# Attention's chunk steps with contractions over 128 rows instead of 96

## The chip, the core and the metric

The kernel runs on one core of a Trainium2 chip. A core has a matrix engine (TensorE, "PE" in the rows, its weight loads "PEld"), a vector engine (VectorE, "DVE"), a scalar engine (ScalarE, "ACT"), GpSimd ("POOL"), and SyncE, whose queue ("SPq") issues most of the transfers. The metric is the device time of one execution in microseconds (us), as the median of several runs.

A matmul on TensorE is a load of the stationary operand and then a stream of the moving operand. Both operands have the contraction index on the partitions (rows) of the on-chip memory. "96*96" in a row of the trace is contraction rows by stationary columns of one matmul.

## The reference, cut to what matters

```python
def _attn_ref(q, k, v, a_re, a_im):          # B, H, S, D = 4, 8, 768, 48
    mag = np.sqrt(a_re * a_re + a_im * a_im)
    scale = np.minimum(mag, 0.999) / (mag + 1e-06)
    ...
    for t in range(S):
        new_re = ar * S_re - ai * S_im
        new_im = ar * S_im + ai * S_re
        S_re, S_im = (new_re + outer(k[t], v[t]), new_im)
        y[:, :, t] = q[t] @ S_re
# then two mixture-of-experts layers on the 3072 x 384 result:
x = _moe_ref(x=x, ...)       # 8 experts of 384 x 1024 and 1024 x 384, one per token
return _moe2_ref(x=x, ...)   # the same sizes, two experts per token
```

The first stage is a linear attention whose state, a complex 48 x 48 matrix per head, decays by a complex factor per channel and time step. The two layers behind it send each token through one and then two of eight experts.

## The kernel before

Attention cuts the 768 time steps into 8 chunks of C = 96. The decays are turned into running products inside each chunk (the scan), q and k are scaled by them, and a chunk then needs only matmuls. The complex numbers of 48 channels lie side by side, so that W2 = 2 x 48 = 96 rows hold one head's q or k.

The four batches are done in two units of UB = 2 batches (`for u in range(NU)`). A unit has three parts:

- **The scan.** 48 links of four small VectorE and GpSimd operations each (L302 to L306), after eight normalisations of the decays (L496 to L513). The first unit does this ahead of everything. The second unit's share runs inside the first unit's chunk steps: one normalisation in each of the steps 1 to 8 (`norms_at`), seven links in each of the steps 9 to 15 (`links_at`).
- **Staging.** 16 slices of q and k are scaled and transposed by TensorE (L641, 128 rows), and ScalarE writes them to `QT` and `KT`, 96 rows x 128 x 96.
- **16 chunk steps** (STEPS = 8 chunks x 2 batches, the batches taking turns). In step n TensorE does, in this order: the scores of step n+1 (L656, eight heads, `KT` by `QT`); the outputs of step n (L672, `V` by `P`, and L673, `Z` by `QT`, eight heads each); the state contribution of step n (L683, `KN` by `V`, result in `W`, not in the last two steps); the transposes of the outputs of step n-1 (L693) and their router logits (L700), which contract over 112 rows.

Around it stand, in each step: VectorE masks the scores (L574, writes `P`), adds the old state to `W` (L584, `X`), and turns the state by the chunk's decay (L592 and L598, `Z`); before L592 the two halves of `X` are swapped by two transfers (L234, L235). SyncE issues everything in one order: `V` of step n+1, the rows of x of step n-2, the swap of step n (it waits for L584), then `KN` of step n+1 (L242). `KN` is a single buffer of 288 KB. Behind it come loads for later: the decays, q and k of the second unit in the first one, and three experts' weights (L742) in steps 1 to 3 of the second one. Each expert's load waits until the one ahead of it has landed, with everything behind it in the queue waiting too.

`V`, `P`, `KN`, `QT`, `KT` and `Z` all have 96 rows, so L656, L672, L673 and L683 contract over 96 rows. After the attention come the two expert layers. Each begins with a router part whose matmul L988 contracts over 96 rows in the first layer and over 128 in the second; the experts' matmuls (L1011, L1027) contract over 128.

Of the kernel before, what the change touches and what calls it, by code (L numbers as in the profile page):

```python
# [34 lines left out]
def attention_phase(nc, q, k, v, a_re, a_im, w_gate, x_dram, k_dram, L, WL, s_exp, experts):  # L35
# [24 lines left out]
    with ExitStack() as ctx:  # L60
# [6 lines left out]
        def sem(name):  # L67
            return ctx.enter_context(nc.semaphore(name))
# [2 lines left out]
        E = room[:, 0:2 * C * D].rearrange("p (x c d) -> p x c d", x=2, d=D)  # L71
        Q = room[:, 2 * C * D:3 * C * D].rearrange("p (c d) -> p c d", d=D)
        K = room[:, 3 * C * D:4 * C * D].rearrange("p (c d) -> p c d", d=D)
        QT = sb("QT", [W2, 128, C])
        KT = sb("KT", [W2, 128, C])
        stage = sb("stage", [128, 2, 2, STJ, W2])
        sq = sb("sq", [128, 2, 2, STJ, D])
        scan_t = sb("scan_t", [128, 2, 2, 2, D])
# [14 lines left out]

        YT = [room_sq[:, 2 * DM:2 * DM + HP * C].rearrange("p (h c) -> p h c", c=C),
              GT_room[:].rearrange("p a b -> p (a b)")[:, 0:HP * C].rearrange("p (h c) -> p h c", c=C)]
        V = sb("V", [C, 2, H, D])
        P = sb("P", [C, 2, HG, C])
        KN = sb("KN", [C, H, W2])
        X = sb("X", [W2, H, D])
        XS = sb("XS", [W2, H, D])  # L100
        Z = sb("Z", [W2, UB, H, D])
        xrow = sb("xrow", [C, 2, DM])
        wg = sb("wg", [128, HP, NE])

# [34 lines left out]
        s_p = sem("s_p")  # L139
        s_yf = sem("s_yf")  # L140
        s_wz = sem("s_wz")
        s_x = sem("s_x")
        s_w = sem("s_w")
        s_xs = sem("s_xs")
# [52 lines left out]
        def _(sp):  # L197
# [47 lines left out]
            load_qk(0, True, True)  # L245
            load_v(0, 0)
            load_gate()
            for u in range(NU):
                for gm in range(u * NST, (u + 1) * NST):
                    m = gm - u * NST  # L250
                    sp.wait_ge(s_stk, gm + 1)
                    sp.dma_start(kd_out[u, :, m * STJ:(m + 1) * STJ], stage[:, gm % 2, 1]).then_inc(s_ks[gm % 2], 16)
                for i in range(2):
                    sp.wait_ge(s_ks[i], 16 * (NST // 2) * (u + 1))
                load_k(u, 0)
                for n in range(STEPS):
                    if n + 1 < STEPS:
                        load_v(u, n + 1)
                    elif u + 1 < NU:
                        load_v(u + 1, 0)  # L260
                    if n >= 2:
                        store(u, n - 2)
                    if n < STATE_STEPS:
                        swap_state(u, n)
                    if n + 1 < STATE_STEPS:
                        load_k(u, n + 1)
                    if u + 1 < NU and n >= 1:
                        if n == 1:
                            sp.wait_ge(s_stq, NST * (u + 1))
                            sp.wait_ge(s_stk, NST * (u + 1))  # L270
                        load_decays(u + 1, SC_ORDER[LOADS * (n - 1):LOADS * n])
                        load_qk(u + 1, n == NSC // LOADS + 1, n == NSC // LOADS + 2)
                    elif u + 1 == NU and 1 <= n <= RW:
                        if n == 1:
                            sp.wait_ge(s_stq, NST * NU)
                            sp.wait_ge(s_stk, NST * NU)
                        load_expert(sp, WL, s_exp, n - 1, *experts, paced=False)
                for n in range(STEPS - 2, STEPS):
                    store(u, n)
# [207 lines left out]
        def _(dve):  # L487
            link = 0

            def normalise(u, i):  # L490
# [21 lines left out]
                    dve.tensor_tensor(ei[:, conj:], ei[:, conj:], t1[:, conj:], ALU.mult)  # L512
                dve.tensor_tensor(er, er, t1, ALU.mult).then_inc(s_norm, 1)  # L513

            for i in range(NSC):
                normalise(0, i)
            scan(dve, s_scan_v, 0, DV, 0)
            for u in range(NU):
# [44 lines left out]
                dve.wait_ge(s_sc, NST * (u + 1))  # L563
                for buf in YT:
                    dve.memset(buf, 0.0)
                dve.memset(Z[:], 0.0).then_inc(s_z0, 1)

                def masked_scores(n):
                    g = u * STEPS + n
# [46 lines left out]
        def _(pe):  # L616
# [11 lines left out]
            for u in range(NU):  # L628
# [20 lines left out]
                def scores(n):  # L649
                    g = u * STEPS + n  # L650
                    for hf in range(2):
                        if g:
                            pe.wait_ge(s_p, 2 * g - 1 + hf)
                        for i in range(HG):
                            col = column(n, hf * HG + i)
                            last = pe.matmul(SC[hf][0:C, i * C:(i + 1) * C], KT[:, col, :], QT[:, col, :],  # L656
                                             start=True, stop=True)
                        last.then_inc(s_s, 1)

                def outputs_and_states(n):  # L660
# [6 lines left out]
                    for h in range(H):  # L667
                        if h % HG == 0:
                            pe.wait_ge(s_p, 2 * g + 1 + h // HG)
                        p, o = divmod(h, 2)  # L670
                        to = Y[ODD * o:ODD * o + D, p * C:(p + 1) * C]
                        pe.matmul(to, V[:, g % 2, h, :], P[:, h // HG, h % HG, :], start=True, stop=False)  # L672
                        last = pe.matmul(to, Z[:, bl, h, :], QT[:, column(n, h), :], start=False, stop=True)  # L673
                    last.then_inc(s_y, 1)
                    if n >= STATE_STEPS:
                        pe.wait_ge(s_sum, states(u, STATE_STEPS - 1))
# [3 lines left out]
                    if states(u, n) > 1:  # L680
                        pe.wait_ge(s_sum, states(u, n) - 1)
                    for h in range(H):
                        last = pe.matmul(W[0:W2, h * D:(h + 1) * D], KN[:, h, :], V[:, g % 2, h, :],  # L683
                                         start=True, stop=True)
                    last.then_inc(s_x, 1)

# [16 lines left out]

                if u == 0:
                    pe.wait_ge(s_wg, 32)
                pe.wait_ge(s_z0, u + 1)
                pe.wait_ge(s_tf, ring)
                scores(0)
# [770 lines left out]
```

## Time and profile before

| | |
|---|---|
| median of 3 runs | 1641.88 us (1639.92 to 1646.54) |
| the profiled execution's own time | 1638.6 us |
| its span, first to last instruction | 1636.7 us |
| TensorE clock granted, mean over the span | 0.85 of full speed |
| TensorE busy | 78% of the span |
| VectorE, GpSimd, ScalarE busy | 49%, 35%, 28% |

The span has these stretches: normalisation and scan of the first unit up to about 125 us, its staging to 182, its chunk steps to 365, the rest of the second unit's scan to 375, its staging to 435, its chunk steps to 595, the first layer's router part to 645, the first layer to 1005, and the second layer from there to the end. The granted clock is a share of full speed: 1.00 is 2.4 GHz and 0.50 is 1.2 GHz, the two levels that it takes. A busy share of TensorE near 100% says that it had an instruction under way all the time, not that it ran at its full pace.

### The profile page before, as it was taken

The numbers are of one execution on the slowest core, as the hardware profiler recorded it, in microseconds if no ns is written. First come the engines' busy times: TensorE is split into PE (matmuls) and PEld (weight loads), VectorE is DVE, ScalarE is ACT, GpSimd is POOL, SyncE is SP. The second block draws the span as 40 slices with busy tenths as digits, with TensorE's granted clock in tenths as the row PEclk, the third lists the DMA queues.
The fourth block names the chain that finished last, engine by engine and source line by source line (L and its number), as shares of the span: only waits on it lengthen the run. The fifth ranks groups of instructions, "written<-read, shape, count | busy, mean of one in ns | idle before, by whom it ended". The sixth has DMA issues, their size and how long they took to land. (4 is left out here: it accounts for less than half of the span.)

```text
span 1636.7 us, 26944 instructions
## 1 busy us (share of the span) xinstructions
PE 1274.7 (78%) x7793; PEld 1156.0 (71%) x7794; DVE 796.1 (49%) x1329; ACT 450.7 (28%) x851; POOL 573.5 (35%) x809
## 2 busy tenths in 40 slices
PE   0005678874589955899999974469999999999997
PEld 0003678863489954789999974459888888889986
DVE  7989567898622246442222232973424425242221
ACT  3007322115411142133233221412222222222221
POOL 2768311587500000342222221033334424243232
PEclk9999855557855555899999997679999999999999
DMA  6002363221293340311111021501332331311110
GB/s 235 0 0 80 101 212 108 67 51 58 84 295 70 79 146 3 96 34 39 32 38 35 25 85 53 182 29 62 129 134 67 129 118 62 126 60 59 55 44 6
DMA packets 105802, 134.44 MB, mean 82 GB/s; under 512 B 60646, under 2 KB 82877, under 8 KB 105232
## 3 DMA queue, kind: packets, MB, share of 16 engines
q1 hardware_dynamic: 90224, 95.83, 18.6%
q0 software_dynamic: 15520, 37.89, 7.3%
q8 instruction: 30, 0.49, 0.1%
q14 instruction: 28, 0.23, 0.0%
HBM read 100.66 MB, written 35.78 MB: 83 GB/s over the span
## 5 line engine op out<-in xcount | busy, mean ns | idle before, releaser
L1027 PE MATMUL G<-WH,hH 128*128 x688 | 239.8, 349 | 10.1 <-DVE hL L1382 10.1
L1011 PE MATMUL G<-WH,xH 128*128 x516 | 216.4, 419 | 27.1 <-DVE xL L1375 10.0
L1027 PE MATMUL G<-WLr,hH 128*128 x688 | 232.7, 338 | 0.0
L1027 PE MATMUL G<-WH,hL 128*128 x688 | 232.6, 338 | 0.0
L1011 PE MATMUL G<-WLr,xH 128*128 x516 | 207.7, 403 | 0.0
L1011 PE MATMUL G<-WH,xL 128*128 x516 | 207.4, 402 | 0.0
L1116 ACT ACTIVATE hH<-TH 128x512 fp32r<-128x512 f32 x172 | 93.5, 595 | 355.4 <-PE TH L1036 355.4
L943 POOL DMA_INDIRECT xg<-x,idx x86 | 107.7, 1253 | 225.8 <-PE TX L998 110.4
L1121 ACT ACTIVATE room<-G 128x512 f32<-128x512 f32 x172 | 103.0, 599 | 293.7 <-PE G L1011 293.7
L1375 DVE TENSOR_TENSOR xL<-TX,xH 128x384 fp32r<-128x384 f32 x86 | 47.8, 556 | 260.4 <-ACT xH L1111 258.8
L1027 PEld LDWEIGHTS G<-WH,hH 128*128 128x128 f32 x688 | 129.3, 188 | 12.0 <-issue 11.9
L1011 PEld LDWEIGHTS G<-WH,xH 128*128 128x128 f32 x516 | 99.7, 193 | 50.8 <-issue 30.0
L1027 PEld LDWEIGHTS G<-WLr,hH 128*128 128x128 f32 x688 | 129.5, 188 | 0.1
L1027 PEld LDWEIGHTS G<-WH,hL 128*128 128x128 f32 x688 | 129.2, 188 | 0.0
L954 POOL DMA_INDIRECT part<-out_dram,idx x55 | 78.2, 1422 | 141.7 <-DMA out_dram<-room,idx 131.5
L1382 DVE TENSOR_TENSOR hL<-TH,hH 128x512 fp32r<-128x512 f32 x172 | 110.5, 684 | 32.0 <-ACT hH L1116 31.9
L1395 DVE SCALAR_TENSOR_TENSOR room<-G,smap,part 128x384 f32<-128x384 f32 x55 | 33.9, 617 | 185.2 <-PE G L1027 97.8
L959 POOL DMA_INDIRECT out_dram<-room,idx x55 | 56.5, 1028 | 180.9 <-DVE room L1395 175.9
L1011 PEld LDWEIGHTS G<-WH,xL 128*128 128x128 f32 x516 | 99.4, 193 | 24.4
L1011 PEld LDWEIGHTS G<-WLr,xH 128*128 128x128 f32 x516 | 100.0, 194 | 20.3
L358 POOL TENSOR_TENSOR sq<-X,Gd 96x384 f32<-96x384 f32 x28 | 23.6, 843 | 233.1 <-DVE X L584 233.1
L632 PE MATMUL T<-ident,scan_t 128*96 128x128 f32 x8 | 2.1, 424 | 132.3 <-DVE scan_t L522 132.3
(239 smaller groups left out, 2402.6 us busy)
## 6 DMA issues: line engine op xcount, KB each, us to landing
WL<-in_moe_w_dram SPq DMA_DIRECT2D x26, 1536.0 KB, 6.8
k_scaled<-stage SPq DMA_DIRECT2D x32, 288.0 KB, 2.1
KN<-k_scaled SPq DMA_DIRECT2D x28, 288.0 KB, 3.7
WL<-in_a_re_dram SPq DMA_DIRECT2D x16, 288.0 KB, 5.1
WL<-in_a_im_dram SPq DMA_DIRECT2D x16, 288.0 KB, 5.4
WL<-in_q_dram SPq DMA_DIRECT2D x2, 2304.0 KB, 11.2
WL<-in_k_dram SPq DMA_DIRECT2D x2, 2304.0 KB, 13.4
V<-in_v_dram SPq DMA_DIRECT2D x32, 144.0 KB, 3.6
```

Source lines behind the costliest of these rows:

```text
L358: g.tensor_tensor(Zd, X[:], Gd[:, bl * H:(bl + 1) * H, c:c + 1].to_broadcast([W2, H, D]), ALU.mult).then_inc(s_zd, 1)
L632: last = pe.transpose(t[0:W2, i * 128:(i + 1) * 128], g_row[:, i, :], ident[:])
L943: g.indirect_dma_start(out=xg[:], out_offset=None, in_=x_in, in_offset=at_rows(t), bounds_check=N - 1, oob_is_err=False).then_inc(s_xg, 16)
L954: g.indirect_dma_start(out=part[:], out_offset=None, in_=x_out, in_offset=at_rows(t), bounds_check=N - 1, oob_is_err=False).then_inc(s_pg, 16)
L959: g.indirect_dma_start(out=x_out, out_offset=at_rows(t), in_=y, in_offset=None, bounds_check=N - 1, oob_is_err=False).then_inc(s_sc, 16)
L1011: m = pe.matmul(G1[j][:], x[:, k * 128:(k + 1) * 128], w[:, bass.ds(slot, 1), at], start=(n == 0), stop=(n == 3 * KD - 1))
L1027: m = pe.matmul(G2[:, 0:DM], x[:, k * 128:(k + 1) * 128], w[:, bass.ds(slot, 1), at], start=(n == 0), stop=(n == 3 * KF - 1))
L1116: act.activation(hH[:, j * 512:(j + 1) * 512], TH[j][:], ACT.Copy).then_inc(s_hh, 1)
L1121: act.activation(h[:, j * 512:(j + 1) * 512], G1[j][:], ACT.Relu).then_inc(s_h, 1)
L1375: dve.tensor_tensor(xL[:], TX[:, 0:DM], xH[:].bitcast(F32), ALU.subtract).then_inc(s_xt, 1)
L1382: dve.tensor_tensor(hL[:, at], TH[j][:], hH[:, at].bitcast(F32), ALU.subtract).then_inc(s_ht, 1)
L1395: dve.scalar_tensor_tensor(out=y, in0=G2[:, 0:DM], scalar=w, in1=part[:], op0=ALU.mult, op1=ALU.add).then_inc(s_y, 1)
```

## The change

The six operands get 128 rows, and the names that the other engines use become the first 96 of them (`V_all[0:C]` and so on). The matmuls L656, L672, L673 and L683 read all 128. The 32 additional rows of `V`, `P` and `KN` are zeroed once by three VectorE memsets at the start; those of `QT` and `KT` by two transfers that copy zeros from the zeroed rows of `V`, 1.5 MiB each; those of `Z` by the memset of `Z`, once a unit, which now spans 128 rows. SyncE waits for the three memsets before it issues the two transfers, TensorE waits for the transfers before the first scores. No instruction changes its place: on every engine the order is that of before, with three memsets more on VectorE and two transfers more on SyncE's queue. The number of matmuls, and the columns of each, stay the same.

```diff
-        QT = sb("QT", [W2, 128, C])
-        KT = sb("KT", [W2, 128, C])
+        QT_all = sb("QT", [128, 128, C])
+        KT_all = sb("KT", [128, 128, C])
+        QT, KT = QT_all[0:W2], KT_all[0:W2]
...
-        V = sb("V", [C, 2, H, D])
-        P = sb("P", [C, 2, HG, C])
-        KN = sb("KN", [C, H, W2])
+        V_all = sb("V", [128, 2, H, D])
+        P_all = sb("P", [128, 2, HG, C])
+        KN_all = sb("KN", [128, H, W2])
+        V, P, KN = V_all[0:C], P_all[0:C], KN_all[0:C]
+        PAD = slice(C, 128)
...
-        Z = sb("Z", [W2, UB, H, D])
+        Z_all = sb("Z", [128, UB, H, D])
+        Z = Z_all[0:W2]
...
             load_gate()
+            zeros = V_all[PAD].rearrange("p a h d -> p (a h d)")
+            sp.wait_ge(s_padz, 3)
+            for to in (QT_all, KT_all):
+                sp.dma_start(to[PAD].rearrange("p b c -> p (b c)").rearrange("p (r x) -> p r x", x=2 * DM),
+                             zeros.unsqueeze(1).to_broadcast([128 - C, 128 * C // (2 * DM), 2 * DM])).then_inc(s_pad, 16)
...
+            for pad in (V_all, P_all, KN_all):
+                dve.memset(pad[PAD], 0.0).then_inc(s_padz, 1)
             for i in range(NSC):
                 normalise(0, i)
...
-                dve.memset(Z[:], 0.0).then_inc(s_z0, 1)
+                dve.memset(Z_all[:], 0.0).then_inc(s_z0, 1)
...
-                            last = pe.matmul(SC[hf][0:C, i * C:(i + 1) * C], KT[:, col, :], QT[:, col, :],
+                            last = pe.matmul(SC[hf][0:C, i * C:(i + 1) * C], KT_all[:, col, :], QT_all[:, col, :],
...
-                        pe.matmul(to, V[:, g % 2, h, :], P[:, h // HG, h % HG, :], start=True, stop=False)
-                        last = pe.matmul(to, Z[:, bl, h, :], QT[:, column(n, h), :], start=False, stop=True)
+                        pe.matmul(to, V_all[:, g % 2, h, :], P_all[:, h // HG, h % HG, :], start=True, stop=False)
+                        last = pe.matmul(to, Z_all[:, bl, h, :], QT_all[:, column(n, h), :], start=False, stop=True)
...
-                        last = pe.matmul(W[0:W2, h * D:(h + 1) * D], KN[:, h, :], V[:, g % 2, h, :],
+                        last = pe.matmul(W[0:W2, h * D:(h + 1) * D], KN_all[:, h, :], V_all[:, g % 2, h, :],
...
                 if u == 0:
                     pe.wait_ge(s_wg, 32)
+                    pe.wait_ge(s_pad, 32)
```

## Rows read from the trace of the kernel before

**Rows 1.** TensorE's granted clock in 40 equal slices of the span, in tenths.
```profile
PEclk9999855557855555899999997679999999999999
```

**Rows 2.** Stretches: length; busy us of PE, PEld, DVE, ACT, POOL; granted clock; DMA share, GB/s.
```profile
388.00:424.00 36.00, 18.38 (x135) 13.82 (x136) 33.00 (x30) 26.91 (x55) 32.55 (x29) 1.00 0.22 85
184.00:192.00 8.00, 8.00 (x114) 7.63 (x113) 2.13 (x4) 0.97 (x2) 0.84 (x1) 0.90 0.14 31
215.00:300.00 85.00, 72.60 (x534) 68.50 (x535) 62.85 (x75) 23.10 (x47) 15.39 (x14) 0.50 0.48 145
300.00:350.00 50.00, 45.01 (x338) 42.50 (x338) 46.44 (x143) 6.52 (x16) 40.82 (x125) 0.50 0.28 66
500.00:580.00 80.00, 80.00 (x607) 76.62 (x606) 21.45 (x40) 12.87 (x31) 6.73 (x8) 0.50 0.32 74
624.00:636.00 12.00, 12.00 (x58) 12.00 (x57) 9.50 (x25) 0.00 (x0) 0.00 (x0) 0.50 0.00 1
1042.00:1050.00 8.00, 6.83 (x44) 6.60 (x44) 7.54 (x9) 3.10 (x2) 0.00 (x0) 0.77 0.79 279
1060.00:1065.00 5.00, 4.20 (x37) 4.02 (x36) 4.58 (x7) 0.00 (x0) 0.00 (x0) 1.00 0.00 0
```

**Rows 3.** TensorE's groups by shape, 388 to 424 us (staging).
```profile
L641 PE MATMUL T<-ident,stage 128*96 128x128 f32 x135 | 18.6, 278 | 18.1 <-POOL stage L326 10.5 <-DVE stage L326 7.5
```

**Rows 4.** The same, 500 to 580 us (chunk steps of the second unit).
```profile
L656 PE MATMUL S<-QT,KT 96*96 96x96 f32 x128 | 22.8, 373 | 0.0
L693 PE MATMUL T<-ident,sq 112*96 112x112 f32 x16 | 3.8, 392 | 0.0
```

**Rows 5.** The same, 622 to 637 us (first layer's router).
```profile
L988 PE MATMUL G<-pay,room 96*128 96x62 f32 x63 | 13.7, 422 | 10.4 <-DVEq L1298 10.4
```

**Rows 6.** The same, 1040 to 1068 us (second layer's router).
```profile
L988 PE MATMUL G<-pay,room 128*128 128x110 f32 x124 | 18.2, 314 | 17.0 <-DVEq L1298 17.0
```

**Rows 7.** Timeline, first unit's steps 0 and 1: start, length, instruction, [idle before].
```profile
181.74 4.53 PE L656 MATMUL S<-QT,KT 96*96 96x96 f32 x32 [1.43 <-DVE Z L566]
...
187.70 1.56 PE L683 MATMUL W<-V,KN 96*96 96x48 f32 x16
...
189.29 0.56 DVE L584 TENSOR_TENSOR X<-W,Z 96x384 f32<-96x384 f32 x1 [0.40 <-PE W L683]
...
189.88 0.65 SPq L234 DMA_DIRECT2D XS<-X  x1
...
191.19 0.58 SPq L242 DMA_DIRECT2D KN<-k_scaled  x1
...
194.84 2.00 PE L683 MATMUL W<-V,KN 96*96 96x48 f32 x16 [2.69 <-DMA KN<-k_scaled]
```

**Rows 8.** Timeline, one turn of the state in the second unit (step 10).
```profile
551.82 0.56 DVE L592 TENSOR_TENSOR sq<-XS,Gx 96x384 f32<-96x384 f32 x1 [2.97 <-DMA XS<-X]
```

**Rows 9.** Timeline, second unit's step 5, behind the experts' loads.
```profile
492.33 0.57 PE L672 MATMUL Y<-P,V 96*48 96x96 f32 x4 [3.37 <-DMA V<-in_v_dram]
...
495.09 2.80 PE L683 MATMUL W<-V,KN 96*96 96x48 f32 x16
```

**Rows 10.** Timeline, end of the attention (step 13's states, the last logits).
```profile
575.68 2.80 PE L683 MATMUL W<-V,KN 96*96 96x48 f32 x16
...
594.66 0.17 ACT L465 ACTIVATE L<-T 96x8 f32<-96x8 f32 x1 [0.65 <-PE T L700]
```

**Rows 11.** Waits, 215 to 300 us: who waited for whom, us in total, times, longest.
```profile
DVE stage L496 <- ACT stage L416: 21.2, 7, 3.0
```

**Rows 12.** Timeline of the start: VectorE's first computing instruction.
```profile
8.23 0.46 DVE L496 TENSOR_SCALAR stage<-stage 128x576 f32<-128x576 f32 x1 [8.10 <-ACT stage L416]
```

**Rows 13.** Timeline, the memset of Z in the second unit.
```profile
435.09 0.70 DVE L566 MEMSET Z<- 96x768 f32 x1
```

**Rows 14.** Issues of transfers: count, KB each, median us to landing.
```profile
KN<-k_scaled SPq DMA_DIRECT2D x28, 288.0 KB, 3.7
WL<-in_q_dram SPq DMA_DIRECT2D x2, 2304.0 KB, 11.2
```

More of the change, by code:

```diff
@@ L141, in attention_phase @@
         s_wz = sem("s_wz")
+        s_padz = sem("s_padz")
+        s_pad = sem("s_pad")
         s_x = sem("s_x")
```

## The prediction

> **What bounds the kernel now.** I read the clock strip first, because the change adds no work for TensorE and takes none away; if it moves the time, something outside the instruction count must move. The strip [rows 1] is near full speed through staging and the experts, and 5 (1.2 GHz) through nearly all chunk steps of the attention. So I cut the span into stretches and looked at what TensorE was doing in each [rows 2].
>
> In the second unit's chunk steps, 500 to 580 us, TensorE is busy 80.00 of 80 us and the clock is 0.50. In staging, 388 to 424, it is busy 18.38 of 36 us and the clock is 1.00. An engine that is busy all the time has the lower clock, one busy half the time the higher. The shapes differ: staging runs 128*96 transposes [rows 3], the chunk steps run 96*96 and 96*48 matmuls and, for about a fifth of the time, 112-row ones [rows 4]. Columns don't separate the two; 96 stationary columns stand in both.
>
> The best comparison is one line of the program that runs in both shapes. L988 with 96 rows and 128 columns [rows 5] keeps TensorE busy 12.00 of 12 us at 0.50, in the stretch 624 to 636 [rows 2]. L988 with 128 rows and 128 columns [rows 6] begins at 0.50 too, but the mean of 1042 to 1050 is already 0.77, and 1060 to 1065 is at 1.00, although the engine is less busy (6.83 of 8 us, 4.20 of 5 us). And the fall goes the same way: the chunk steps begin at 181.74 [rows 7] at the upper clock which the transposes left; dense 96-row work then loses it (0.90 for 184 to 192, 0.50 throughout 215 to 300) [rows 2]. What all low stretches share is a contraction over fewer than 128 rows, so I take the clock to follow the rows in use.
>
> **The trace against the notes.** The Trainium skill (TensorE: Matmul & The Clock Gate, Part 1) says that the granted clock rises when the engine is busy, and its part on LDWEIGHTS says that the row count of a load doesn't matter for its time. By the first of these the second unit's dense steps would run at 2.4 GHz already and padding would give nothing. The stretch of 500 to 580 us disagrees with it: busy 80.00 of 80 us, at 0.50. I go by the rows, and keep the page's rule as a rival below.
>
> **Which stretches the clock can shorten.** Two units, two answers.
>
> First unit, steps 1 to 8: between 215 and 300 us VectorE is busy 62.85 us [rows 2] and waits 21.2 us for ScalarE's square roots [rows 11]; together 84.05 of 85. It never waits for TensorE. Steps 9 to 15: VectorE is busy 46.44 of 50 us [rows 2] with the scan, and the second unit can't begin before that scan ends at about 375. A faster TensorE gains nothing here. What it may gain is the end of step 1's state matmul, half at the upper clock already (2.00 us instead of 1.56 [rows 7]), 0.4 us ahead of everything that follows.
>
> Second unit, no scan: steps 5 to 13 run from 495.09 [rows 9] to 575.68 [rows 10], 80.59 us for 8 steps, 10.07 us each, all of it TensorE. Its state matmul takes 2.80 us at 0.50 [rows 10] and 1.56 at 1.00 [rows 7]; in that ratio the step's PE work becomes 10.07 x 1.56 / 2.80 = 5.6 us. But then another chain is late. `KN` is one buffer, and its next load stands in SyncE's queue behind the swap, which waits for the state. At the upper clock the first unit shows it [rows 7]: states from 187.70, sum at 189.29 (1.59), swap issued at 189.88 (0.59), `KN` issued at 191.19 (1.31), next states at 194.84 after waiting for `KN` (3.65). That is 7.14 us a step, and it shows TensorE waiting 2.69 us for it. The median landing is 3.7 us [rows 14]. The other chain, the turn of the state, is shorter: 1.59 + 0.56 + 2.97 for the swap [rows 8] + about 1.1 for L592 and L598 + 1.0 for two maskings = 7.2 at most before the outputs of two steps later, which have a whole step of slack. So 7.1 us a step, TensorE busy 5.6 / 7.1 = 79%, more than the 51% that staging needed to hold the upper clock [rows 2].
>
> **The sum, second unit.**
> - Step 0 ran at the upper clock before as well: 0.
> - Steps 1 to 4 lie under the experts' loads. The outputs of step 5 began at 492.33 after waiting 3.37 us for `V` [rows 9], which lands behind the third expert. Each expert's load waits for the last one, so this chain is set by bandwidth; only its start moves forward, by the shorter state matmul of step 1 (2.80 - 1.56 = 1.2 us). TensorE idles in this part and will lose the clock in places, which costs nothing while `V` is what is waited for. After it, the first step runs partly at the lower clock. I take 1.2 us gained by the states of step 5, and for step 5 itself 8.3 us (2.80 in place of 1.59, the rest of the chain unchanged) where it took 10.07: 1.8 gained.
> - Steps 6 to 12, 7 steps from 10.07 to 7.1: 20.8 us.
> - The end: 594.66 - 575.68 = 19.0 us from the states of step 13 to the last logits [rows 10]. At the upper clock the last outputs wait for the turn and the masking of step 13's state (7.2 less one masking, 6.7), run 1.6 (half of their about 2.8), and the copy, transposes and logits behind them, 4.3 before, take about 3.1: 11.4. Gained 7.6.
>
> Together with the 0.4: 0.4 + 1.2 + 1.8 + 20.8 + 7.6 = 31.8 us. Everything behind the attention starts earlier by as much. It has no transfer outstanding from before (the experts' weights land before 495 in either case), and L988 in the first router stays at 96 rows, as now.
>
> **What the change adds.** Three memsets of 32 x 768 on VectorE; one of 96 x 768 took 0.70 us [rows 13], so 2.1 us, ahead of an engine that idles 8.10 us at the start [rows 12]: hidden, and 2.1 us if it were not. Two transfers of 1.5 MiB, issued behind q and k. A transfer of 2304 KB took 11.2 us [rows 14]; for two of 1536 KB from 32 partitions I allow 15 to 45 us, after about 13 us. They are needed at 181.74 [rows 7]; over 120 us of cover, no gain possible. The wait of SyncE for the memsets holds up nothing that is due before 125 us. The memset of `Z` keeps its columns. A matmul over 128 rows: no 96-column one of the same form stands at both row counts, but L988 with 128 rows and 110 moving columns took 314 ns on average, with 96 rows and 62 moving columns at 0.50 422 ns [rows 5, 6]. The bound below is zero, the bound above is 4/3 of the time per matmul; I take zero, since the transposes with 128 rows and 128 moving columns took 278 ns [rows 3] against 373 for 96 rows and 96 columns at 0.50 [rows 4].
>
> **The numbers.** The profiled execution took 1638.6 us for a span of 1636.7, 1.9 us outside it; it lies 3.3 us below the median of 1641.88. 1638.6 - 31.8 = 1606.8 in its terms, 1610.1 in those of the median. I predict 1609.5 us.
>
> **Rivals.**
> - *The clock stays down.* Busy share sets it (the page's rule above), or the added zeros don't count since nothing in those rows ever switches. For: the 112-row matmuls are in the chunk steps and don't lift it. Against: L988 in the second router works on one-hot rows, almost all zeros, and gets 1.00. Time: 1642, 1640 to 1645. 13 in 100.
> - *The clock comes and goes.* In the gaps for `KN` it falls back, or 48-column matmuls count for less. For: the pauses of some 1.5 us in each step. Against: staging has pauses of about half its time. With half of the steps at the lower clock, half of 31.8: 1626, from 1615 to 1636. 10 in 100.
> - *Less is hidden than I think, or the transfers are quicker.* The chain of `KN` could shrink to the PE work of 5.6 us only if `KN` landed in 2.2; the shortest bound is that, 1.5 x 8 = 12 us more, 1598. This is inside the forecast's own range at its lower end.
> - *Slower: 128 rows cost time and the clock stays.* The mechanism is a load or stream that takes 4/3 for four row groups in place of three. The outputs, scores and states are about 8.1 of 10.07 us a step; 2.7 us more on 15 steps of the second unit is 40 us, 1682. It decides (over 0.5%, 8.2 us) from 7% a matmul on. Against: the 278 ns above. 4 in 100.
>
> **Chances and range.** The forecast, a step of 7 to 7.5 us at the upper clock, 73 in 100; its own range is 1600 to 1618. A measurement of this kernel tells 0.5%, 8.2 us, from no change. Faster by more than that: forecast and nearly all of the second rival, 83 in 100; within it 13; slower 4. The range that leaves out no more than 2 in 10 reaches into the second rival: 1599 to 1626.
>
> **What would show it.** The clock strip: 9 or 8 in the slices of 184 to 208 us and of the second unit's steps, where 5 stood, with lower values only where TensorE waits. State matmuls of 1.56 us in place of 2.80. In the waits, `KN` at the head of TensorE's, 1 to 2 us a step, from nearly nothing. State matmuls 7.1 us apart. The first unit's steps still 12 us apart and its scan still ending near 375. The strip still at 5 while TensorE is busy would make the prediction wrong; so would steps under 6.5 us apart, which would mean that I have the chain of `KN` wrong.

## The result, and the profile after

The changed kernel took 1614.97 us (median of 4 executions, 1613.25 to 1618.81), the kernel before 1640.9 us in the same session (4 executions, 1638.59 to 1646.54). The ratio is 0.9846, with a 95% interval of 0.9828 to 0.9865: 26 us or 1.5% faster, where 31.8 us were forecast. The profiled execution took 1613.25 us for a span of 1611.2, so the two profiled spans differ by 1636.7 - 1611.2 = 25.5 us. I account for these 25.5.

The strip of the granted clock after the change, to be held against [rows 1]:

```profile
PEclk9999877767978857999999996689999999999999
```

The fives of the chunk steps have gone (the one that is left, 564 to 604 us, is the end of the attention and the first router), but what stands there is mostly 6 to 8, not 9. The clock now comes and goes. The stretches show where (columns as in [rows 2]):

```profile
183.00:186.00 3.00, 3.00 (x21) 3.00 (x20) 1.11 (x2) 0.00 (x0) 0.00 (x0) 0.50 0.54 122
184.00:192.00 8.00, 8.00 (x91) 7.60 (x91) 2.13 (x4) 0.97 (x2) 0.84 (x1) 0.77 0.05 8
215.00:300.00 85.00, 52.46 (x532) 49.21 (x532) 62.80 (x74) 23.11 (x47) 15.40 (x14) 0.78 0.49 145
505.00:556.00 51.00, 44.57 (x532) 42.21 (x532) 19.14 (x38) 11.41 (x28) 5.89 (x7) 0.87 0.42 101
541.00:546.00 5.00, 5.00 (x42) 5.00 (x43) 1.45 (x4) 0.66 (x2) 0.84 (x1) 0.67 0.22 59
```

In the second unit's steps the clock is 0.87 instead of 0.50, and TensorE is busy 44.57 of 51 us. In the first unit, 215 to 300 us, the time TensorE was busy for about the same records (532, before 534) fell from 72.60 to 52.46 us [rows 2], and VectorE is busy 62.80 us, before 62.85. Two short stretches are at or near the lower clock although TensorE computes on 128 rows without a pause: 183 to 186 at 0.50 (before, this stretch was at 0.58 already), and 541 to 546 at 0.67.

The timeline shows the spacing. First the start of both units and the scan's end between them, then the second unit (in each row: start, length, instruction; in brackets the idle time before it and what ended it):

```profile
181.62 5.40 PE L669 MATMUL S<-QT,KT 128*96 128x96 f32 x32 [1.59 <-DVE Z L579]
...
376.21 0.43 DVE L535 COPY scan_t<-WL 128x192 f32<-128x192 f32 x2 [0.19 <-POOL WL L317]
...
437.06 4.45 PE L669 MATMUL S<-QT,KT 128*96 128x96 f32 x32 [1.88 <-DVE Z L579]
...
442.93 1.56 PE L696 MATMUL W<-V,KN 128*96 128x48 f32 x16
...
494.36 0.57 PE L685 MATMUL Y<-P,V 128*48 128x96 f32 x4 [6.04 <-DMA V<-in_v_dram]
...
497.12 2.10 PE L696 MATMUL W<-V,KN 128*96 128x48 f32 x16
...
526.71 1.56 PE L696 MATMUL W<-V,KN 128*96 128x48 f32 x16 [1.58 <-DMA KN<-k_scaled]
528.30 0.55 DVE L597 TENSOR_TENSOR X<-W,Z 96x384 f32<-96x384 f32 x1 [1.59 <-PE W L696]
...
529.21 2.85 PE L669 MATMUL S<-QT,KT 128*96 128x96 f32 x16
...
530.07 0.58 SPq L248 DMA_DIRECT2D KN<-k_scaled  x1
...
540.87 1.56 PE L696 MATMUL W<-V,KN 128*96 128x48 f32 x16 [1.59 <-DMA KN<-k_scaled]
...
543.81 2.85 PE L669 MATMUL S<-QT,KT 128*96 128x96 f32 x16
...
549.36 1.61 PE L696 MATMUL W<-V,KN 128*96 128x48 f32 x16
...
556.37 1.56 PE L696 MATMUL W<-V,KN 128*96 128x48 f32 x16 [1.48 <-DMA KN<-k_scaled]
...
567.19 0.16 ACT L476 ACTIVATE L<-T 96x8 f32<-96x8 f32 x1
```

The states of steps 5 to 13 start at 497.12 and 556.37: 59.25 us for eight steps, where 80.59 stood. The first of them took 8.20 us, six took 7.0 to 7.3, and one, 540.87 to 549.36, took 8.49. `KN` is issued 1.77 us after the sum began (528.30 to 530.07). In four of the six TensorE pauses 1.5 to 1.8 us for `KN`. In the other two, one of them the step that begins at 526.71, the scores ran at the lower clock wholly or in part (2.85 and 2.53 us in place of 1.58), and that slower work filled the pause without making the step longer. In the step of 8.49 us scores and outputs both ran at the lower clock. The waits of 436 to 570 us (us in total, times, longest) show the two loads that TensorE now waits for:

```profile
PE Y L685 <- DMA V<-in_v_dram: 14.5, 3, 6.1
...
PE W L696 <- DMA KN<-k_scaled: 11.4, 6, 2.8
```

Before, in the same stretch, these were 5.7 us (2 times) for `V` and 4.1 us (2 times) for `KN`. The 25.5 us come from these places (the first two lines give the time of the event since the start, the others the length of the stretch; the second line's gain is what is added to the first's):

| stretch, by its events | before | after | gained | forecast |
|---|---|---|---|---|
| start to first unit's first states | 187.70 | 188.78 | -1.1 | 0 |
| to the states of the second unit's step 0 | 440.43 | 442.93 | -1.4 | +0.4 |
| to the states of step 5 | 54.66 us | 54.19 us | +0.5 | +1.2 |
| steps 5 to 12 | 80.59 us | 59.25 us | +21.3 | +22.6 |
| states of step 13 to the last logits | 18.98 us | 10.82 us | +8.2 | +7.6 |
| last logits to the end | 1042.0 us | 1044.0 us | -2.0 | 0 |

The second line is nearly all the first scores of the second unit: 4.45 us for the 32 records, which before took 3.16 at the upper clock:

```profile
435.84 3.16 PE L656 MATMUL S<-QT,KT 96*96 96x96 f32 x32 [1.23 <-DVE Z L566]
```

These first scores can't be put down to the change. The clock at which they run varies from one execution to the next, whatever the rows. Two lines from kernels of the next section show it: with the router's matmuls over 128 rows too, the first unit's first scores over 128 rows; and with the pads but without the rows, the second unit's over 96 rows:

```profile
181.65 3.13 PE L669 MATMUL S<-QT,KT 128*96 128x96 f32 x32 [1.27 <-DVE Z L579]
```

```profile
435.21 4.44 PE L669 MATMUL S<-QT,KT 96*96 96x96 f32 x32 [1.66 <-DVE Z L579]
```

The last line of the table holds 0.8 us up to POOL's `ident` memset of the router and 1.2 us in the untouched rest of the program, which took 1039.7 to 1042.5 us in the traces of other kernels with the same code there; I read that as scatter.

The pads cost nothing that shows. VectorE's memset of the first pad runs at 1.04, well ahead of its first wait for data, and the second of the two transfers has landed by 44 us, for a first use at 181.6 (a timeline row, then two rows of the list of issues: KB each, us to landing):

```profile
1.04 0.70 DVE L527 MEMSET V<- 32x768 f32 x1 [0.91 <-PEq L1481]
...
QT<-V SPq DMA_DIRECT2D x1, 1536.0 KB, 23.4
KT<-V SPq DMA_DIRECT2D x1, 1536.0 KB, 19.4
```

### The profile page after: what moved, and what is told of

It is laid out like the page before. It is cut to its first block and busy times, and to the rows that moved or that the text cites. A ratio compares the mean times of both kernels' runs of the same rounds, so it can differ in the third digit from the quotient of the medians.

```text
span 1611.2 us, 26950 instructions
## 1 busy us (share of the span) xinstructions
PE 1194.4 (74%) x7793; PEld 1079.5 (67%) x7794; DVE 797.7 (50%) x1332; ACT 449.9 (28%) x851; POOL 574.7 (36%) x809
## 5 line engine op out<-in xcount | busy, mean ns | idle before, releaser
L669 PE MATMUL S<-QT,KT 128*96 128x96 f32 x512 | 76.9, 331 | 48.2 <-DVE P L587 44.7
L669 PEld LDWEIGHTS S<-QT,KT 128*96 128x96 f32 x512 | 71.2, 239 | 49.7 <-DVE P L587 45.8
```

Of the source, the lines that this page charges most:

```text
L669: last = pe.matmul(SC[hf][0:C, i * C:(i + 1) * C], KT_all[:, col, :], QT_all[:, col, :], start=True, stop=True)
```

## Experiments: which part of the change counts

Each diff stands against the changed kernel unless the text says otherwise. All times are medians, or the single execution where only one was taken; "before" is the kernel before on the same chip in the same session.

**The pads without the rows.** All memsets and transfers stay, and the matmuls read 96 rows again.

```diff
-pe.matmul(..., KT_all[:, col, :], QT_all[:, col, :], ...)
+pe.matmul(..., KT_all[0:96, col, :], QT_all[0:96, col, :], ...)
 # the outputs (L685, L686) and states (L696) likewise
```

> The changed kernel with its memsets, its two zeroing transfers and its waits, but with the four matmul lines reading rows 0 to 95 only. Theory (the 128 rows lift the clock, the rest is free): the clock strip is that of the kernel before, 5 in the second unit's steps, state matmuls 2.80 us, steps 10.07 us apart, span 1637 +- 3. Rival (something else of the edit, memory placement or timing, makes the difference): a span near 1612.

It took 1644.27 us (one execution), before 1640.12 (7 executions, 1633.79 to 1649.9): no gain. Its second unit, 505 to 556 us:

```profile
505.00:556.00 51.00, 51.00 (x386) 48.89 (x386) 13.96 (x26) 8.14 (x20) 4.19 (x5) 0.50 0.33 76
```

TensorE is never idle and gets through 386 records where the changed kernel gets through 532. The gain is in what the matmuls read, not in the placing of the buffers or the transfers.

**112 and 97 rows.** The same diff with `0:112`, and with `0:97`: a third of the pad, and a single row of it.

```diff
+pe.matmul(..., KT_all[0:112, col, :], QT_all[0:112, col, :], ...)
```

> The changed kernel with all four matmul lines over rows 0 to 111 in place of 0 to 127; sixteen of the zero rows are left out and every group of 32 rows is touched. If what counts is that all 128 rows are streamed, or a count of rows near 128: the clock stays at 0.50 in the second unit's steps and the span is about 1637. If what counts is that the fourth group of 32 rows is in use at all: clock and span as with 128 rows, 1611 +- 4. In proportion to rows: in between, with more dips than with 128.

> The changed kernel with all four matmul lines over rows 0 to 96, one zero row more than the 96 of before, the other 31 left out. With 112 rows the clock rose. If it is the fourth group of 32 rows being in use that counts: clock and span as with 112 and 128 rows, 1608 to 1616. If it is the number of rows: 97 is as good as 96, clock 0.50 in the second unit, 1637 to 1643.

112 rows took 1612.84 us (one execution), where 128 took 1613.25 to 1618.81. 97 rows took 1636.32 (one execution) against 1644.37 for before (7 executions, 1638.57 to 1646.85). The window of 112 rows, then that of 97:

```profile
505.00:556.00 51.00, 42.96 (x533) 40.68 (x532) 19.26 (x37) 12.36 (x30) 5.88 (x7) 0.90 0.44 102
```

```profile
505.00:556.00 51.00, 51.00 (x386) 48.90 (x385) 14.04 (x27) 8.65 (x22) 4.19 (x5) 0.50 0.32 73
```

So 128 rows aren't needed, and a first row beyond the 96 does not do: the 97-row window is that of the 96-row kernel within one record. The strip of the 97-row kernel has the fives too (`9999655557855555899999997679999999999999`). It came in 8 us below the median of before, under its lowest execution, but it is one execution, and its chunk steps behind the experts' loads are 10.07 us like those of before; the cause is open.

**Only the scores over 128 rows.** The outputs and states read 96 rows.

```diff
-pe.matmul(to, V_all[:, g % 2, h, :], P_all[:, h // HG, h % HG, :], ...)
+pe.matmul(to, V_all[0:96, g % 2, h, :], P_all[0:96, h // HG, h % HG, :], ...)
 # L686 and L696 likewise
```

> The changed kernel with the padding used by the scores alone (2.8 of 10.07 us of TensorE's work in a step); outputs and states read 96 rows again. If the clock follows the share of TensorE's time spent on matmuls with the fourth group of rows, scores and the 112-row router matmuls make up about 47%: the clock rises for part of the time at most, a span of 1620 to 1640. If any such work is enough, the 112-row matmuls (19% of the time) would have lifted it before; so a full rise, 1611 to 1615, would mean a bound between 19 and 47%.

1618.97 us (one execution), just below the 1620 to 1640 expected, and the clock between those of the two kernels:

```profile
505.00:556.00 51.00, 47.69 (x486) 45.57 (x486) 16.94 (x33) 10.83 (x27) 5.88 (x7) 0.73 0.38 88
```

Its steps 6 to 9 start 7.1 us apart, then come steps of 8.4, 10.1 and 8.8 us. A mixture of 128-row and 96-row matmuls gets the upper clock for part of the time. I read it so that what counts adds up over all that TensorE does and isn't a property of one matmul.

**The router's matmuls too.** Transposes and logits inside the chunk steps also over 128 rows.

```diff
-last = pe.transpose(t[0:C, p * 128:p * 128 + YR], YT[g % 2][0:YR, p, :], ident[0:YR, 0:YR])
+last = pe.transpose(t[0:C, p * 128:(p + 1) * 128], YT[g % 2][:, p, :], ident[:])
-last = pe.matmul(t[0:C, 0:NE], YT[g % 2][0:YR, p, :], wg[0:YR, p, :],
+last = pe.matmul(t[0:C, 0:NE], YT[g % 2][:, p, :], wg[:, p, :],
```

> The changed kernel with the transposes of the outputs and the router logits over 128 rows too (they have 112); each transpose streams 128 columns instead of 112. If the remaining dips of the clock to 0.50 in the second unit come from the share of TensorE's time with fewer than 128 rows (1.0 of 7.07 us a step), they go: no step of 8.5 us any more, 2 to 6 us faster than the changed kernel (ratio to before 0.980 to 0.983). If they come from the pauses for KN, nothing changes: 0.984 to 0.985.

1615.64 us (1611.44 to 1616.9), ratio 0.9842 (0.9788 to 0.9896), the same as the change. Its steps 6 to 12 have one of 10.06, one of 8.64 and one of 8.29 us among them. The 112-row matmuls aren't what brings the clock down.

## Experiments: the pauses, and what bounds the steps next

**`KN` ahead of the swap in SyncE's queue.** This tests two things at once: that a step is 7.1 us because of the chain of `KN`, and that the clock falls because TensorE pauses for it.

```diff
-                    if n < STATE_STEPS:
-                        swap_state(u, n)
 (the load of k stays where it is)
+                    if n < STATE_STEPS:
+                        swap_state(u, n)
```

> The changed kernel with the load of KN for step n+1 issued before the swap of step n in SyncE's queue, which takes the sum on VectorE and the issue of two swaps (about 1.8 us) out of the chain from one state matmul to the next. Theory (at the upper clock a step is bound by the chain of KN): steps of 5.6 to 5.8 us instead of 7.07 behind the experts' loads, 8 to 12 us off the span, ratio to before 0.977 to 0.980. Rival (steps are bound by TensorE itself or by the turn of the state): still about 7, 0.984. If pauses cause the dips of the clock, they become rarer.

1592.41 us (1592.17 to 1598.87), ratio 0.9707 (0.9656 to 0.9758), against 0.9846 for the change alone. The second unit after the experts' loads:

```profile
505.00:540.00 35.00, 35.00 (x498) 33.55 (x498) 15.04 (x30) 10.04 (x26) 5.73 (x7) 1.00 0.55 139
```

All steps behind the loads are 5.41 us apart (one 5.43), TensorE has no pause, and the clock is 1.00 throughout. The 5.6 us of TensorE's work that I had worked out as the floor of a step was 5.41. And where the pauses go, the dips go: no step in this stretch is off. I had expected 8 to 12 us over the change and got 22.6 in the medians. In the traces the gain is 14.2 us (span 1597.0): the attention's end comes 15.2 us sooner, of which 11.9 us are steps 5 to 12 and 3.1 an earlier first state of the second unit (439.81). The rest lies in which executions were traced: this one is 6.5 us above its median, that of the change 1.7 us below. Why they differ so I can't say.

**The same exchange on the kernel before.**

```diff
 (against the kernel before: the same lines moved)
```

> The kernel before the change (96 rows) with KN's load ahead of the swap alone. Theory: at the lower clock a step takes 10.07 us of TensorE's own work and nothing waits for KN, so the earlier load gives nothing behind the experts' loads; steps stay at 10.07 us and the ratio is 0.995 to 1.002. Rival (the order of the queue is worth 22 us by itself, as it was on top of the change): 0.986.

1636.35 us (9 executions), before 1641.64 (12), ratio 0.9963 (0.9941 to 0.9985).

```profile
500.00:540.00 40.00, 40.00 (x304) 38.31 (x304) 10.72 (x20) 6.52 (x16) 3.36 (x4) 0.50 0.29 74
```

Its steps stay at 10.07 us. In the medians an earlier `KN` is worth 0.4% while TensorE at 1.2 GHz is the bound (the traced execution is no shorter than that of before, 1636.5 against 1636.7 us, and doesn't show where), and three to four times that on top of the change (0.9846 to 0.9707). The chain of `KN` was a bound hidden behind another, as the prediction has it.

**The experts' transfers spread.** With `KN` first, what is left are the waits for `V` behind the experts' loads (18.1 us in three waits in the kernel with `KN` first). I spread their six transfers over steps 1, 3, ... 11.

```diff
-                    elif u + 1 == NU and 1 <= n <= RW:
+                    elif u + 1 == NU and n % 2 and n < 4 * RW:
-                        load_expert(sp, WL, s_exp, n - 1, *experts, paced=False)
+                        load_part(n // 2)      # one transfer of 1536 KB
```

> The changed kernel with KN's load ahead of the swap, and the six transfers of the experts' weights issued one each in the second unit's steps 1, 3, 5, 7, 9 and 11 instead of all in steps 1 to 3. Theory (the remaining loss in steps 1 to 5 is V queued behind the weights): the waits for V of 18 us go to under 5, all steps come near 5.4 us, the states of step 13 stand about 72 us behind those of step 0 instead of 101, span 1565 to 1578, ratio to before 0.955 to 0.963. Rival (the volume of 9 MB sets that time wherever it is issued): 1585 to 1595, 0.970. No pauses, so the clock should stay at 1.00 from about the fifth us of the steps on.

1588.36 us (1586.82 to 1593.04), ratio 0.9671 (0.9637 to 0.9705). This missed its expectation of 1565 to 1578 us. The waits of 436 to 560 us:

```profile
PE Y L693 <- DMA V<-in_v_dram: 14.5, 4, 4.4
```

The waits went from the beginning into the middle of the unit and hardly shrank: each `V` stands right behind one transfer of 1536 KB. Steps of 5.4 to 5.9 us alternate with steps of 8.9 to 10.8. The three pauses of over 3 us are followed by work at the lower clock (state matmuls of 2.80, 2.80 and 2.14 us); the one of 2.8 us is not (1.56).

**The transfers halved.** Twelve transfers of 768 KB, one in each of steps 1 to 12.

```diff
-                        load_part(n // 2)      # 1536 KB, steps 1, 3, ... 11
+                        load_part(n - 1)       # 768 KB, steps 1, 2, ... 12
```

> As the one with the six spread transfers, but each cut in two: twelve transfers of 768 KB, one in each of the second unit's steps 1 to 12. A half takes about 2.5 us at 320 GB/s, so V, issued behind it, should land within its 4 us of slack. Theory: waits for V under 5 us in the second unit, states of step 13 about 75 us behind those of step 0 (98 with six transfers), span 1565 to 1575, ratio 0.953 to 0.960. Rival (the swaps or KN become late instead): 1580 to 1590, 0.967.

1577.94 us (1575.86 to 1584.1), ratio 0.9632 (0.9609 to 0.9656). The waits of 436 to 560 us, of `V` and of `KN`:

```profile
PE Y L699 <- DMA V<-in_v_dram: 5.1, 5, 2.0
...
PE W L710 <- DMA KN<-k_scaled: 3.9, 5, 1.1
```

The states of steps 0 and 13 lie 83.4 us apart, where the change alone has 113.4, `KN` first 100.7 and the six large transfers 98.0. I had reckoned with about 75 and missed by 8. Thirteen steps of 5.41 us would be 70.3; of the 13 us above that, the waits for `V` and `KN` are 9.0, in pauses of up to 2 us. The granted clock over 436 to 520 us is 0.98 all the same, against 0.87 in the change with its pauses of 1.6 us. So the length of a pause alone doesn't decide whether the clock falls.

## Experiments: is it the rows?

97 rows not lifting the clock and 112 lifting it already spoke against a plain rule on rows. The next two put it to the test outside the attention.

**The first router over 128 rows.** Its one-hot matmul (L988 before, L1002 after) has 62 moving columns. On top of the spread kernel its operands got 32 more rows of zeros.

```diff
-pay = sb("pay", [P, cols, 2, NT])
+pay_all = sb("pay", [128, cols, 2, NT])     # rows P..127 of pay and room set to 0
-m = pe.matmul(G2[:, 0:2 * NT], lo1[:, c, :], pay[:, c]...,
+m = pe.matmul(G2[:, 0:2 * NT], room[:, c, :], pay_all[:, c]...,
```

> As the one before it, and the first router's one-hot matmul (L988 of the kernel before) over 128 rows, 32 of them zeros, zeroed by GpSimd ahead of it. If the rule found in the chunk steps holds at other places, its 64 matmuls rise to the upper clock after 3 to 5 us and the wait of VectorE for them, 3.2 us, goes: 2 to 3.5 us less than without. Rival (one-hot operands with 96 live rows don't lift it, or GpSimd's zeroing comes late): no change or 1 to 3 us more.

1589.74 us (1586.6 to 1592.57), ratio 0.9669 (0.9638 to 0.9699): the same as without it. The line itself, and the stretch inside it:

```profile
578.94 13.88 PE L1019 MATMUL G<-pay,room 128*128 128x62 f32 x64 [10.51 <-DVEq L1329]
...
580.00:592.00 12.00, 12.00 (x59) 12.00 (x58) 8.64 (x25) 0.00 (x0) 0.00 (x0) 0.50 0.00 1
```

13.88 us for 64 records, as long as over 96 rows in the kernel with halved transfers:

```profile
561.57 13.91 PE L1016 MATMUL G<-pay,room 96*128 96x62 f32 x64 [10.42 <-DVEq L1326]
```

128 rows, TensorE busy throughout, and the lower clock to the end. The rule on which the prediction stood is wrong as it was put.

**Bursts by themselves.** TensorE is idle up to 121 us of the changed kernel. I put eight bursts of matmuls of the identity there, their results unused, each held back by a semaphore so that pauses lie between them.

```diff
+for at, when, rows, cols, wide, count in (
+        (s_norm, 1, 96, 96, 96, 32), (s_norm, 3, 128, 96, 96, 32), (s_norm, 5, 112, 96, 96, 32),
+        (s_norm, 7, 104, 96, 96, 32), (s_scan_v, 10, 128, 128, 62, 26), (s_scan_v, 30, 128, 128, 110, 26),
+        (s_scan_v, 50, 96, 128, 110, 26), (s_scan_v, 70, 97, 96, 96, 32)):
+    pe.wait_ge(at, when)
+    for i in range(count):
+        pe.matmul(W[0:cols, 0:wide], ident[0:rows, 0:cols], ident[0:rows, 0:wide], start=True, stop=True)
```

> The changed kernel with eight bursts of fp32 matmuls of the identity by itself added on TensorE, where it idles during the first unit's normalisation and scan (15 to 118 us). The results are not used. In order, rows x stationary columns x moving columns: 96x96x96, 128x96x96 (rows 96 to 127 are zero), 112x96x96 (the same for 96 to 111), 104x96x96, 128x128x62, 128x128x110, 96x128x110, 97x96x96; 32 or 26 matmuls each, 8 to 11 us at the lower clock. If rows alone decide: the bursts of 112 and 128 rows rise to the upper clock within about 5 us (a matmul's spacing of 0.35 us goes to 0.19), those of 96 and 97 don't. Then 128x128x62 rises as well, which the first router's one-hot matmul did not do with 128 rows. If the moving columns count too: 128x128x62 stays down and 128x128x110 rises. If live rows count and zero rows don't: 128x96x96 stays down here. 104 rows: open.

The kernel took 1617.47 us (one execution). The bursts (start, length; rows*stationary columns, then rows x moving columns):

```profile
14.68 8.64 PE L639 MATMUL W<-ident 96*96 96x96 f32 x64 [14.68 <-DVE WL L524]
...
27.48 7.28 PE L639 MATMUL W<-ident 128*96 128x96 f32 x64 [4.15 <-DVE WL L524]
...
40.30 7.85 PE L639 MATMUL W<-ident 112*96 112x96 f32 x64 [5.54 <-DVE WL L524]
...
53.31 8.15 PE L639 MATMUL W<-ident 104*96 104x96 f32 x64 [5.16 <-DVE WL L524]
...
65.74 11.36 PE L639 MATMUL W<-ident 128*128 128x62 f32 x52 [4.27 <-DVE WL L317]
...
79.05 7.69 PE L639 MATMUL W<-ident 128*128 128x110 f32 x52 [1.96 <-DVE WL L317]
...
92.36 11.44 PE L639 MATMUL W<-ident 96*128 96x110 f32 x52 [5.62 <-DVE WL L317]
...
105.66 7.62 PE L639 MATMUL W<-ident 97*96 97x96 f32 x64 [1.86 <-DVE WL L317]
```

And stretches inside the fifth to the eighth burst:

```profile
66.00:76.00 10.00, 10.00 (x48) 10.00 (x49) 8.99 (x31) 0.00 (x0) 8.37 (x31) 0.50 0.00 0
...
84.00:86.00 2.00, 2.00 (x20) 2.00 (x19) 1.76 (x7) 0.00 (x0) 1.64 (x8) 1.00 0.00 0
...
94.00:102.00 8.00, 8.00 (x39) 8.00 (x39) 7.17 (x25) 0.00 (x0) 6.67 (x26) 0.50 0.01 2
...
110.00:112.00 2.00, 2.00 (x26) 2.00 (x25) 1.83 (x8) 0.00 (x0) 1.70 (x7) 1.00 0.00 0
```

Three things are to be seen. With 128 rows and 128 stationary columns it depends on the moving columns: 62 stay at 0.50 for 11.36 us, 110 rise to 1.00. With 128 stationary and 110 moving columns it depends on the rows: 96 stay at 0.50 for 11.44 us, 128 rise. And a dense burst of 96 rows, 96 stationary and 96 moving columns rises too (8.64 us for its 64 records; the other bursts of 96 columns, over 97 to 128 rows, took 7.28 to 8.15, in no order of rows), although 80 us of the chunk steps before the change didn't; those have 48-column matmuls among them. So rows and moving columns both count. But 96 rows rise with 96 stationary columns and fewer moving ones, and stay down with 128 stationary ones: the stationary columns may count as well, and no pair of bursts differs in them alone. Each burst was run once. Bursts of 97 and 104 rows rise as well, the one of 97 although 97 rows did nothing in the chunk steps; it stands behind seven other bursts, and I can't say how much of its rise is theirs. The first burst's window has to be read by spacing: the clock column shows 1.00 there before TensorE's first matmul, while the records come at the lower clock's pace.

**The first router with 128 rows and 124 moving columns.** On the kernel with halved transfers, both the rows and the moving columns of the one-hot matmul are padded with zeros.

```diff
+PW = 4 if first else 2
-m = pe.matmul(G2[:, 0:2 * NT], lo1[:, c, :], pay[:, c]...,
+m = pe.matmul(G2[:, 0:PW * NT], room[:, c, :], pay_all[:, c]...,
```

> As the kernel with KN first and the weights in twelve halves, and the first router's one-hot matmul over 128 rows and 124 moving columns instead of 96 and 62; the added rows and columns are zeros and the added results are not read. With 128 rows and 62 columns it had stayed at the lower clock. If moving columns count beside rows, as the bursts say, this one rises within 3 to 6 us of its start, its 64 matmuls take 10 to 11.5 us instead of 13.9, VectorE's wait for them of 3.2 us shrinks to under 1, and the span loses about 2 to 3 us. If zeros in the moving operand don't count: 13.9 us and no rise. In time: 0.960 to 0.963 against 0.9632, at the edge of what can be told.

1575.2 us (1572.76 to 1578.23), before 1642.11, ratio 0.9589 (0.9565 to 0.9613). The line, and the stretches inside it:

```profile
566.40 9.11 PE L1027 MATMUL G<-pay,room 128*128 128x124 f32 x64 [10.52 <-DVEq L1339]
```

```profile
568.00:570.00 2.00, 2.00 (x12) 2.00 (x11) 1.78 (x4) 0.00 (x0) 0.00 (x0) 0.50 0.00 0
570.00:572.00 2.00, 2.00 (x20) 2.00 (x19) 1.97 (x3) 0.00 (x0) 0.00 (x0) 0.99 0.04 8
```

Twice the moving columns in 9.11 us where half of them took 13.91, because the clock rises on the way. Here the theory of rows and columns together foretold a rise in a place where the one of rows alone had failed. The attention's end lay 4.3 us later in this trace than in that of the kernel without it (POOL's `ident` memset at 538.53 against 534.26), so the two profiled spans (1576.5 and 1574.1) don't show the 4.8 us. The medians of the two differ by 2.7 us and the intervals of their ratios touch, so the total is at most a little better. It has the lowest median found, 2.5% below the change under study.

## Why the prediction held, and where it failed

**The clock is what the change moves: shown.** The pads alone give nothing at 0.50, the wider matmuls do at 0.87. The rival of a clock that stays down fell, and with it busy share alone as what decides: TensorE is busy 51.00 of 51 us at 0.50 with 96 rows and 44.57 of 51 at 0.87 with 128. By the rule cited from the Trainium skill (TensorE: Matmul & The Clock Gate, Part 1) the first of these would have the upper clock; the measurement decides against it.

**"What all low stretches share is a contraction over fewer than 128 rows": wrong.** This is the step that failed in its substance. That it cost nothing is luck: the change goes to 128 rows in matmuls whose columns were enough. 112 rows do as well, 97 in the chunk steps don't, and 128 rows with 62 moving columns stay at 0.50. I had one line of the program at both row counts [rows 5, 6] and read the difference as rows; the moving columns differed as well, 62 and 110, and stood in the same rows. I had looked at the stationary ones alone.

**"More than the 51% that staging needed to hold the upper clock": wrong.** I took a busy share of 79% at 128 rows for enough. In three of the steps 6 to 12 TensorE fell back; in two of them this filled the pause for `KN` and cost nothing, in one it cost 1.4 us (8.49 for 7.08). `KN` first, without pauses behind the experts' loads, has none of it there. The second rival was thus half true: the clock does come and go.

**That the chunk steps begin at the upper clock which the transposes left, and 0 us for step 0: misread and mis-sized.** The row named for it has 4.53 us for 32 records [rows 7], where the second unit's first scores took 3.16: a part of them ran at the lower clock before the change too (0.58 in 183 to 186 us). The first scores of a unit run at either clock. Over all traces here the same 32 records took 3.13 to 4.53 us with 96 rows and 3.13 to 5.43 with 128. In the two traces compared they took 0.9 us more in the first unit and 1.3 more in the second. That is most of the 2.5 us lost up to the second unit's first states, and these traces don't tie it to the change or to the pauses for `KN`.

**The chain of `KN`: right.** 7.08 us a step in the undisturbed ones against 7.1 forecast, a pause of 1.6 us in it, and its removal brings TensorE's own 5.41. The forecast's term for steps 5 to 12 was 22.6 us and 21.3 came.

**Steps 1 to 4: right in mechanism, wrong in size.** The experts' loads set them, but the start gained only 0.5 us of 1.2. TensorE's waits for `V` grew from 5.7 to 14.5 us: what its faster work gave was waited away there. With `KN` first and the transfers halved most of these waits are gone (5.1 us), and the ratio goes from 0.9707 to 0.9632.

**The first unit: right.** Its sums lie 12.0 us apart as before (217.21, 229.26, 241.24), its scan ends at 376.21 (374.96 before). The 0.4 us it was to gain turned into a loss of 1.2, of which the slow first scores are 0.9.

**The end: 8.2 us against 7.6. Pads: nothing, as forecast.** A state matmul over 128 rows takes 1.56 us for 16 records, to the digit what it took over 96 at the upper clock [rows 7], so the row count costs no time; the rival in which it costs a third fell. For the load of the stationary operand the Trainium skill (TensorE: Matmul & The Clock Gate, LDWEIGHTS) states the same: its time goes by the columns and not by the contraction rows.

Terms missed: -0.7 (steps 1 to 4), -1.3 (steps 5 to 12), +0.6 (the end), -2.9 (up to the second unit's first states, 2.5 lost where 0.4 was to be gained), -2.0 behind the attention; together -6.3, which is 31.8 - 25.5. The forecast of 1609.5 us is 0.6 below what its own sum gives (1610.1), without a reason; and the 1.6 us for the last outputs are 2.8 in the ratio of 1.56 to 2.80, not half.

What stays open: how rows, columns and pauses weigh against each other. The runs give a few points, not the law. The added rows of the attention's operands held zeros only; whether other data there would act otherwise was not tried.

## What to carry to other kernels

When a stretch is full of small fp32 matmuls and TensorE is at 1.2 GHz though always busy, try a contraction over more rows, the added ones zeros that are set once: over 128 rows a matmul took no longer than over 96 at the same clock, and here it cut such steps from 10.07 to 7.1 us. Where the moving side is short too (62 columns in the first router), rows alone did nothing and rows with more moving columns did. Then look for what was hidden behind the slow engine before counting the gain: over a third of what the clock can give in a step (7.1 to 5.41 of 10.07 to 5.41 us) came only with `KN`'s place in the queue, and that reordering was worth 0.4% by itself and 1.4% on top. And when two rows of a profile are compared to find a rule, list everything in which they differ.

## What the hardware showed that I had not expected

- Rows of zeros raise the granted clock: from 0.50 to 0.87 in the chunk steps with 32 added rows, to 0.90 with 16.
- 128x128 stationary with 62 moving columns kept TensorE at 0.50 through a dense burst of 11.36 us, one with 110 moving columns, 7.69 us long, rose to 1.00.
- The transfer of 1536 KB from 32 partitions held up the queue that issued it for 10.81 us:

```profile
13.09 10.81 SPq L257 DMA_DIRECT2D QT<-V  x1
```
